# A chunked linear recurrence: each chunk's triangular system solved with N in two fp16 parts instead of one exact fp32 round

### What does this kernel compute?

```python
def _attn_ref(r, k, v, w, a, b) -> np.ndarray:
    B, H, S, D = r.shape
    state = np.zeros((B, H, D, D), dtype=np.float32)
    y = np.zeros_like(r)
    for t in range(S):
        kt, vt, rt = (k[:, :, t], v[:, :, t], r[:, :, t])
        wt, at, bt = (w[:, :, t], a[:, :, t], b[:, :, t])
        y[:, :, t] = np.einsum('bhd,bhde->bhe', rt, state)
        Sa = np.einsum('bhde,bhe->bhd', state, at)
        state_decay = state * wt[:, :, None, :] - np.einsum('bhd,bhe->bhde', Sa, bt)
        state = state_decay + np.einsum('bhd,bhe->bhde', vt, kt)
    return y.astype(np.float32)

def _moe_ref(x, w_gate, w1, w2) -> np.ndarray:
    N, D = x.shape
    E = w_gate.shape[1]
    logits = x @ w_gate
    logits = logits - logits.max()
    P = np.exp(logits)
    for _ in range(8):
        P /= P.sum(1, keepdims=True) + 1e-09
        P /= P.sum(0, keepdims=True) + 1e-09
        P *= N / E
    out = np.zeros((N, D), dtype=np.float32)
    for e in range(E):
        h = np.maximum(x @ w1[e], 0.0)
        ye = h @ w2[e]
        out += P[:, e:e + 1] * ye
    return out.astype(np.float32)

def _moe2_ref(x, w_in, w_out) -> np.ndarray:
    h = x @ w_in
    alpha = 1.0
    g = np.where(h > 0.0, h, alpha * (np.exp(np.minimum(h, 0.0)) - 1.0))
    return (g @ w_out).astype(np.float32)

...
    attn_out = _attn_ref(**attn_kwargs)
    B, H, S, D = attn_out.shape
    x = np.ascontiguousarray(attn_out.transpose(0, 2, 1, 3)).reshape(B * S, H * D)
    x = _moe_ref(x=x, **moe_kwargs)
    return _moe2_ref(x=x, **moe2_kwargs)
```

### Which lines change?

The matrix N is held as two fp16 tiles, n_hi (ScalarE) and n_lo = n_t - n_hi (GpSimd, a new low_part ahead of later_only). The second of the four rounds becomes the exact one and multiplies by both parts, 16 fp16 products of 40 columns. The third and fourth rounds are corrections by n_hi alone. The fp32 round with n_t is gone. After the exact round VectorE does two chained operations, z_new and the remainder zz; after the third round ScalarE copies the scaled correction (correction) for the fourth, and VectorE updates z_new beside it. The fourth round lands in another bank, yps[:, 2, :]. ScalarE copies a_t scaled by 2^14, so that N's fp16 parts and all products carry that scale, and it makes one more copy of the right side (xs). The transposes of the state (state_by_rows) move ahead of y_by_head. The inverse is cut in a quarter, a quarter and a half: two quarters after zz, the half after the solution. The sum for the NaN test is taken over four columns of y's bank in output, except in the last four octets. The final test is scaled accordingly.

```diff
-ROUGH = 2
+NEWS = 3
 BIG = 1e18
 NORM = 0.5
+
+
+SCALE = 2.0 ** 14
+AGAIN = 2.0 ** 6
+FLOOR = 1e-6
 
 
...
+        n_hi = chunk_sb("n_hi", [P, PAIRS, 2, P], F16)
+        n_lo = chunk_sb("n_lo", [P, PAIRS, 2, P], F16)
         ak_t = chunk_sb("ak_t", [P, PAIRS, 2, P])
         rv_t = chunk_sb("rv_t", [P, PAIRS, 2, P])
         rs_t = chunk_sb("rs_t", [P, PAIRS, 2, P])
+        xs = chunk_sb("xs", [P, H, D])
         xf = chunk_sb("xf", [P, H, D])
-        x_b = chunk_sb("x_b", [P, PAIRS, 2, D], BF16)
-        z_b = chunk_sb("z_b", [P, PAIRS, 2, D], BF16)
-        zz = chunk_sb("zz", [P, PAIRS, 4, HP])
-        zf = chunk_sb("zf", [P, PAIRS, 4, HP])
+        x_b = chunk_sb("x_b", [P, H, D], F16)
+        z_b = chunk_sb("z_b", [P, H, D], F16)
+        zz = chunk_sb("zz", [P, H, D], F16)
+        zf = chunk_sb("zf", [P, H, HP])
         mtmp = chunk_sb("mtmp", [P, PAIRS, 2, D])
         mt = chunk_sb("mt", [P, B, PAIRS, P])
         mb = chunk_sb("mb", [P, B, PAIRS, P])
...
@@ -676,6 +685,13 @@
                 mine = own[0:PR].rearrange("p q (o d) -> p o (q d)", o=1).broadcast_to([PR, PAIRS, 2 * D])
                 nc.gpsimd.tensor_tensor(wend[0:PR, bb % 2].rearrange("p i q d -> p i (q d)"), mine, last,
                                         ALU.mult).then_inc(c_wend, 1)
+
+            def low_part(g, bb):
+
+                for q in range(2):
+                    pool.wait_ge(c_nb, 2 * (g * B + bb) + q + 1)
+                    nc.gpsimd.tensor_tensor(n_lo[:, :, q, :], n_t[:, :, q, :], n_hi[:, :, q, :], ALU.subtract)\
+                      .then_inc(c_nlo, 1)
 
             def later_only(tj, g, bb):
 
@@ -704,6 +720,7 @@
             def chunk(g, last=False):
                 for bb in range(B):
                     base = jobs_before(g * B + bb)
+                    low_part(g, bb)
                     later_only(base - 1, g, bb)
...
@@ -985,18 +1002,25 @@
                 o = g * B + bb
                 act.wait_ge(c_nm, 2 * o + 2)
                 for q in range(2):
-                    nc.scalar.activation(n_b[:, :, q, :], n_t[:, :, q, :], ACT.Copy).then_inc(c_nb, 1)
+                    nc.scalar.activation(n_hi[:, :, q, :], n_t[:, :, q, :], ACT.Copy).then_inc(c_nb, 1)
 
             def right_side(g, bb):
 
                 act.wait_ge(c_x, g * B + bb + 1)
-                nc.scalar.activation(x_b[:], pz.rearrange("p (i q d) -> p i q d", i=PAIRS, q=2)[:, :, :, 0:D],
+                nc.scalar.activation(x_b[:], pz.rearrange("p (h d) -> p h d", h=H)[:, :, 0:D],
                                      ACT.Copy, scale=-1.0).then_inc(c_xc, 1)
-                nc.scalar.activation(xf[:], pz.rearrange("p (h d) -> p h d", h=H)[:, :, 0:D],
-                                     ACT.Copy, scale=-1.0).then_inc(c_xc, 1)
-
-            def channels(tj, dst, bank=None):
-                job(tj, dst[0:PR], pairs(PR), bank)
+                for tile, scale in ((xs, -1.0), (xf, -1.0 / SCALE)):
+                    nc.scalar.activation(tile[:], pz.rearrange("p (h d) -> p h d", h=H)[:, :, 0:D],
+                                         ACT.Copy, scale=scale).then_inc(c_xc, 1)
+
+            def channels(tj, dst, bank=None, scale=1.0):
+                job(tj, dst[0:PR], pairs(PR), bank, scale)
+
+            def correction(g, bb):
+
+                act.wait_ge(c_zj, (g * B + bb) * ROUNDS + 3)
+                nc.scalar.activation(z_b[:], pz.rearrange("p (h d) -> p h d", h=H)[:, :, 0:D], ACT.Copy,
+                                     scale=-AGAIN / SCALE).then_inc(c_again, 1)
...
@@ -1014,10 +1038,12 @@
                 if following:
                     previous(tj, *following)
                     channels(tj, v_t)
+                correction(g, bb)
+                if following:
                     if 0 <= g * B + bb - 1 < UPDATES:
                         job(tj, mb[0:PR, (bb - 1) % B, :, 0:PR], lambda bank: pairs(PR)(bank)[:, :, 0:PR])
                     channels(tj, r_t[:, following[1] % 2])
-                    channels(tj, a_t, pw)
+                    channels(tj, a_t, pw, SCALE)
                 else:
                     for t in range(3):
...
             previous(first, 0, 0)
             channels(first, r_t[:, 0])
             channels(first, v_t)
-            channels(first, a_t, pw)
+            channels(first, a_t, pw, SCALE)
             channels(first, b_t)
             channels(first, k_t)
...
+            def solution_pair(p):
+
+                return zf[:, 2 * p:2 * p + 2, :].rearrange("p q d -> p (q d)")
+
+            def solution_by_channels(tj):
+
+                bank = job_bank(tj)
+                for p in range(PAIRS):
+                    ins = nc.tensor.transpose(of_pair(bank, p), solution_pair(p), ident[:])
+                ins.then_inc(c_tj, 1)
...
@@ -1188,14 +1222,16 @@
                                                stop=last and p == PAIRS - 1 and q == 1, skip_group_check=True)
                 return ins
 
-            def rough_by_head(bank, weights, vectors):
+            def rough_by_head(bank, parts, vectors):
 
                 for p in range(PAIRS):
                     for q in range(2):
                         at = p * P + q * HP
-                        ins = nc.tensor.matmul(bank[:, at:at + D], weights[:, p, q, :], vectors[:, p, q, :],
-                                               start=(p == 0 and q == 0), stop=(p == PAIRS - 1 and q == 1),
-                                               skip_group_check=True)
+                        for weights in parts:
+                            ins = nc.tensor.matmul(bank[:, at:at + D], weights[:, p, q, :], vectors[:, 2 * p + q, :],
+                                                   start=(p == 0 and q == 0 and weights is parts[0]),
+                                                   stop=(p == PAIRS - 1 and q == 1 and weights is parts[-1]),
+                                                   skip_group_check=True)
                 return ins
...
@@ -1227,57 +1263,60 @@
                     if not empty:
                         y_state(buf, bb)
                 pe.wait_ge(c_nb, 2 * o + 2)
-                pe.wait_ge(c_xc, 2 * o + 1)
-                rough_by_head(pu, n_b, x_b).then_inc(c_zj, 1)
+                pe.wait_ge(c_xc, 3 * o + 1)
+                rough_by_head(pu, [n_hi], x_b).then_inc(c_zj, 1)
                 if following:
                     w_by_tokens(tj, *following)
                     pe.wait_ge(c_rv[1 - buf], fills(*following) * 3 * 16)
                     slots_by_channels(tj, vp[:, 1 - buf])
                 else:
                     keep_busy(pw, 2)
-                pe.wait_ge(c_za, o * ROUNDS + 1)
-                rough_by_head(pz, n_b, z_b).then_inc(c_zj, 1)
-                pe.wait_ge(c_rvm, 2 * o + 2)
+                pe.wait_ge(c_xc, 3 * o + 3)
+                pe.wait_ge(c_za, o * NEWS + 1)
+                pe.wait_ge(c_nlo, 2 * o + 2)
+                rough_by_head(pz, [n_hi, n_lo], z_b).then_inc(c_zj, 1)
+                if 0 <= o - 1 < UPDATES:
+                    state_by_rows(tj, o - 1)
                 if o in LATE:
                     pe.wait_ge(c_ya, o)
                     y_state(buf, bb)
                 else:
+                    pe.wait_ge(c_rvm, 2 * o + 2)
                     y_by_head(kt[:, buf], rv_t, first=empty)
-                pe.wait_ge(c_za, o * ROUNDS + 2)
-                by_head(pz, n_t, zz, first=True, last=True).then_inc(c_zj, 1)
-                if o in LATE:
-                    y_by_head(kt[:, buf], rv_t)
+                pe.wait_ge(c_za, o * NEWS + 2)
+                rough_by_head(pz, [n_hi], zz).then_inc(c_zj, 1)
                 if not last:
                     for p in range(PAIRS):
                         nc.tensor.matmul(of_pair(pu, p)[0:PR, 0:PR], heads_of(kt[:, buf], p), heads_of(vp[:, buf], p),
                                          start=(p == 0), stop=False, skip_group_check=True)
-                if 0 <= o - 1 < UPDATES:
-                    state_by_rows(tj, o - 1)
-                pe.wait_ge(c_za, o * ROUNDS + 3)
-                rough_by_head(pz, n_b, z_b).then_inc(c_zj, 1)
+                if o in LATE:
+                    pe.wait_ge(c_rvm, 2 * o + 2)
+                    y_by_head(kt[:, buf], rv_t)
+                pe.wait_ge(c_again, o + 1)
+                rough_by_head(yps[:, 2, :], [n_hi], z_b).then_inc(c_zj, 1)
                 if following:
                     by_channels(tj, rp[:, 1 - buf])
                     a_by_channels(tj, *following)
                     a_done = tj.now()
                 else:
                     keep_busy(pw, 2)
-                pe.wait_ge(c_za, o * ROUNDS + 4)
-                slots_by_channels(tj, zf)
+                pe.wait_ge(c_za, o * NEWS + 3)
+                solution_by_channels(tj)
                 sa_done = tj.now()
                 if not following:
                     keep_busy(pw, 2)
                 if not last:
                     for p in range(PAIRS):
```

(99 more changed lines are left out.)

### Where does the old version spend its time?

How to read it: one execution, slowest core, us unless ns; L and a number is a source line. 1 busy time by engine, 2 the same in 40 slices (tenths; PEclk the granted TensorE clock), 3 DMA queues, 4 the chain that set the end, 5 groups by cost and what they waited for, 6 DMA issues and landing times.

```text
span 2154.8 us, 35914 instructions
## 1 busy us (share of the span) xinstructions
PE 2136.5 (99%) x14714; PEld 1931.0 (90%) x14714; DVE 1352.6 (63%) x2430; ACT 803.8 (37%) x1419; POOL 409.5 (19%) x376
## 2 busy tenths in 40 slices
PE   9999999999999999999999999999999999999999
PEld 8899999888889999998998999999999999999898
DVE  7888888753557555555555555555555566766665
ACT  4433333333224333334333343333343333433333
POOL 5433333301232112111111111111111110110100
PEclk9999999999999999999999999999999999999999
DMA  6444434331110000000000000000000000000001
GB/s 104 66 66 66 66 66 66 62 93 35 47 47 1 28 11 18 28 1 28 28 1 28 28 1 28 28 1 28 28 1 27 28 1 28 1 28 27 1 22 52
DMA packets 193781, 70.50 MB, mean 33 GB/s; under 512 B 153424, under 2 KB 189776, under 8 KB 193616
## 3 DMA queue, kind: packets, MB, share of 16 engines
q1 hardware_dynamic: 193616, 68.19, 14.3%
HBM read 60.31 MB, written 7.86 MB: 32 GB/s over the span
## 4 chain that ended last, share of the span: by engine, by line
PE 96%; DVE 2%; ACT 2%; POOL 0%; issue 0%; DVEq 0%; POOLq 0%; ACTq 0%
PE up L1442 19%; PE up L1401 12%; PE yps L1499 9%; PE yps L1500 9%; PE yps L1501 9%; PE up L1449 7%; PE misc L1186 4%; PE yps L1418 4%; PE yps L1416 4%; PE yps L1417 4%; PE yps L1140 3%; PE up L1155 2%; PE up L1113 2%; PE up L1163 1%; PE misc L1179 1%; PE up L1140 1%
## 5 line engine op out<-in xcount | busy, mean ns | idle before, releaser
L1960 DVE SCALAR_TENSOR_TENSOR tok<-yps,prob,tok 128x320 f32<-128x320 f32 x672 | 343.0, 546 | 134.8 <-PE yps L1501 134.6
L1499 PE MATMUL yps<-w2h,hh 128*128 128x320 f32 x1344 | 414.9, 309 | 0.6 <-DVE hl L1943 0.4
L1501 PE MATMUL yps<-w2h,hl 128*128 128x320 f32 x1344 | 415.3, 309 | 0.0
L1500 PE MATMUL yps<-w2l,hh 128*128 128x320 f32 x1344 | 415.2, 309 | 0.0
L898 ACT ACTIVATE up<-up 128x512 f32<-128x512 f32 x252 | 146.7, 582 | 396.8 <-PE up L1442 395.1
L1499 PEld LDWEIGHTS yps<-w2h,hh 128*128 128x128 f32 x1344 | 252.6, 188 | 21.9 <-DVE hl L1943 1.4
L1500 PEld LDWEIGHTS yps<-w2l,hh 128*128 128x128 f32 x1344 | 252.3, 188 | 10.5
L1501 PEld LDWEIGHTS yps<-w2h,hl 128*128 128x128 f32 x1344 | 252.3, 188 | 0.0
L702 POOL TENSOR_TENSOR w1l<-w1l_raw,w1h 128x768 fp32r<-128x768 f32 x68 | 102.9, 1513 | 606.4 <-ACT w1h L807 606.4
L1943 DVE SCALAR_TENSOR_TENSOR hl<-up,hh 128x512 fp32r<-128x512 f32 x168 | 115.4, 687 | 161.5 <-ACT hh L910 161.5
L1943 DVE SCALAR_TENSOR_TENSOR hl<-hl_raw,hh 128x512 fp32r<-128x512 f32 x168 | 117.0, 696 | 147.3 <-ACT hh L910 147.3
(11 more groups left out here) (241 smaller groups left out, 4194.6 us busy)
## 6 DMA issues: line engine op xcount, KB each, us to landing
w2l_raw<-in_moe_w SPq DMA_DIRECT2D x16, 640.0 KB, 5.6
w1l_raw<-in_moe_w SPq DMA_DIRECT2D x32, 256.0 KB, 3.1
xr_raw<-x_dram SPq DMA_DIRECT2D x12, 512.0 KB, 4.0
w1l_raw<-in_moe_w SPq DMA_DIRECT2D x32, 128.0 KB, 3.6
wp<-in_w SPq DMA_DIRECT2D x24, 160.0 KB, 3.1
rp<-in_r SPq DMA_DIRECT2D x24, 160.0 KB, 3.1
vp<-in_v SPq DMA_DIRECT2D x48, 80.0 KB, 3.2
raw<-in_a SPq DMA_DIRECT2D x24, 160.0 KB, 3.6
```

The costliest lines, as they stand in the source:

```text
L1499: nc.tensor.matmul(o, hh[:, tile, c], wh, start=first, stop=False)
L1500: nc.tensor.matmul(o, hh[:, tile, c], wl, start=False, stop=False)
L1501: ins = nc.tensor.matmul(o, hl[:, tile, c], wh, start=False, stop=last)
L1960: nc.vector.scalar_tensor_tensor(out=acc, in0=yps[:, s, 0:DM], scalar=prob_of(blk * NSUB + s, e), in1=acc, op0=ALU.mult, op1=ALU.add).then ...
```

### How long did it take before?

| what | before |
|---|---|
| time, median of 3 runs | 2156.24 us (2155.63 to 2157.1) |
| the profiled execution's own time | 2156.89 us |
| span of its profile | 2154.8 us |
| TensorE matmul busy (PE) | 2136.5 us, 99% |
| TensorE weight load busy (PEld, overlaps PE) | 1931.0 us, 90% |
| VectorE busy (DVE) | 1352.6 us, 63% |
| ScalarE busy (ACT) | 803.8 us, 37% |
| GpSimd busy (POOL) | 409.5 us, 19% |
| chain that ended last | PE 96%, DVE 2%, ACT 2% |
| TensorE's granted clock | 1.0 of full speed over the whole core |

### What happened to the run time?

Run time went down by 1.5%.

The kernel with the change took 2123.07 us (median of 4 runs, 2122.08 to 2124.27) against 2156.15 us before, a ratio of 0.9846 with a 95% interval of 0.9829 to 0.9863.

What follows compares the result with a forecast made beforehand. The prediction took TensorE to bound the recurrence: 4.5 us instead of 5.5 per octet, with 0.15 given back, saves about 0.85 us, times 24 is 20 us. From 2156 us it forecast 2136 us, range 2128 to 2144.

Steps and rivals of the forecast that it cites:

- TensorE bounds the recurrence: In the recurrence, an octet of 18.08 us costs what TensorE must do in it; 24 octets make about 434 us.
- the fp32 round of 1.78 us goes: In each octet's rounds, the fp32 weight loads, from 201.90 to the next group's at 203.68, are taken out.
- The price of a set of 8 fp16 products: In the rounds, 8 products cost 0.28 us; five sets take 1.40 us instead of 2.62, giving TensorE 1.22 us per octet.
- The waits for the answers: Between second round and solution's transposes, 0.2 us of waiting beyond the present one, for zz and the solution.
- a late b: Behind the solution, the half inverse ends 0.15 us later relative to TensorE, so b comes late by that.
- the present wait of 0.22 us: TensorE's existing wait in the rounds; the forecast's 0.2 us of waiting was put beyond it.
- The sum: Per octet, 4.5 us instead of 5.5 and 0.15 given back: about 0.85 us, times 24 is 20 us.
- The end of the recurrence: Behind the last octet, no loss was charged; the feed-forward stages were only to start earlier.
- the strongest way to the other side: GpSimd's low part makes the inverse and b late by 1.1 us more than TensorE gains: about 2182 us; slower 0.02.

### Why the gain was larger than forecast

The change made the kernel faster by 33 us (2156.15 to 2123.07) because the recurrence is bound by TensorE's work in order, and in each of its 24 octets an exact fp32 round of 1.78 us gave way to fp16 products. With everything of the change kept but the exact round back in fp32, the kernel took 2156.43 us against 2156.76 before: this round is the whole gain, and the rest of the change adds up to about nothing. The forecast of 20 us had the mechanism right and two terms of its sum too large, the price of the added products and, above all, the waits; a third, the loss at the recurrence's end, it put at nothing. Point by point:

- **That TensorE bounds the recurrence** was right. With 8 more fp16 products per octet in the kernel after, the octet grew by 0.21 us, which is 5 us in all, and the time by about 6 us, one of them from a low clock that lasted longer at the recurrence's end. With 0.48 us more work on VectorE between the rounds, the octet stayed at 16.54 us and the ratio to before stayed within 0.0003.
- **That the fp32 round of 1.78 us goes** was right, and the cause is its type, not its width. The old kernel with 40 columns instead of 128 in that round still spent 1.78 us on it (2154.88 against 2157.09 us). It is recorded as 16 loads of fp32 weights, 111 ns apart; a product with fp16 weights follows the last after 26 ns. That it is the loads that set the pace is a reading and not shown by a run of its own. Two other fp32 groups fit it: 8 loads of 104 columns took 0.75 us, 94 ns each, and 16 loads of 64 columns 0.85 us without the idle time, 53 ns each. A third shows that the columns are not the whole of it: 16 loads of 128 columns on only 40 rows took 0.89 us (211.46 to 212.35 before), 56 ns each. The Trainium skill, page "TensorE: Matmul & The Clock Gate", section "LDWEIGHTS (loading the stationary operand)", gives columns divided by 1.2 as nanoseconds, which is 107 for 128 columns. The trace has 111, close to it. The same page, section "Weight-path perf modes — Fast Weight Load (FWL) and DoubleRow", says that loads of 128 weights that are not fp32 are split into four parallel chunks. The drop from 111 to 26 ns would fit that; the section itself gives a measured speed-up of about two on trn2, where the spacing here fell by a factor of 4.3, and no run here shows the split by itself.
- **The price of a set of 8 fp16 products** was the first term that was mis-sized. The prediction took the 0.28 us of the weight loads' row. That row's duration ends with the last load's own 0.1 us, which overlaps the next group. By spacing one more set costs 0.20 us; doubling the third round raised it from 0.20 to 0.40. The two added sets, and a fourth round that takes 0.27 us where it took 0.19, cost 0.36 us per octet (0.09 for the second round's new set, 0.19 for the third round, 0.08) where 0.56 were charged. This is 0.20 us per octet, 5 us in all.
- **The waits for the answers** were the second and larger error. The prediction added 0.2 us of waiting for the remainder and the solution, and 0.15 us for a late b. The trace after shows neither: VectorE's last update of z ended 0.06 us before TensorE reached the transposes that use it, and b's transposes came 2.57 us behind those, against 2.58 before. The update came only just in time: when 0.48 us more work on VectorE made it 0.07 us later, the transposes came 0.08 us later. That still cost nothing, because TensorE waits for ScalarE's copy of the transposed solution right behind them anyway (0.23 us, then 0.18). On top of it, the present wait of 0.22 us for the correction was counted as staying. It is gone, and the transposes of the state, which stood ahead of it and were moved, take 0.49 us where they and the wait took 0.63. This is 0.35 and 0.14 us per octet, 12 us in all.
- **The sum**: 0.85 forecast, plus 0.20, 0.35 and 0.14, is 1.54 us per octet, the measured 18.08 to 16.54. Times 24 it is 37 us. Both errors pointed the same way; the next one pointed the other way, so the forecast missed by less than these two terms alone would have made it.
- **The end of the recurrence** was put at nothing. The change moves the long part of the final test ahead of the last octet's first update, where TensorE waits for it. TensorE stood still for 2.5 us; 0.8 us after it had started again its granted clock fell to 0.50, the 1.2 GHz level, for 3.4 us, and was 1.00 again behind. Without that part of the test the wait was gone, the clock stayed at 1.00, and the last octet's stretch up to the feed-forward stage was 3.4 us shorter. So 37 less 3.4 is 33.6 us, where the spans of the two profiles differ by 33.9.
- **GpSimd's new subtractions**, the strongest way to the other side, did no harm. They take 1.17 us each, twice per octet, and GpSimd's idle time before wfull fell from 39.9 to 12.7 us in all. But the inverse's last part began 0.26 us behind the solution's transposes, against 0.21 before, and b's transposes, which need it, came no later.

### What carries over to other kernels?

Where the products are small, price a matmul group by the spacing to the next group's start, not by the duration of its rows. Ask what the weights' type costs before what the width costs. Splitting an fp32 weight matrix into two 16-bit parts paid here although it doubled the products, because 16 products with fp16 weights took 0.41 us and 8 with fp32 weights 1.78 us in a stretch that TensorE bounds. Before adding waits to a sum, lay the dependent engine's operations beside TensorE's remaining work and see which ends later. Look also at whether a wait that stands there anyway would swallow a late answer, and look at the last iteration by itself, where there is less other work to hide behind.

### What did the runs show of the hardware?

- Eight fp32 products with 128x128 weights took 1.78 us with 128 streamed columns and 1.78 us with 40. They are recorded as 16 loads of 111 ns spacing. Eight loads of fp32 weights of 104 columns were 94 ns apart, sixteen of 64 columns 53 ns, and sixteen of 128 columns on 40 rows 56 ns.
- Eight fp16 products with 128x128 weights and 40 columns took 0.20 us by spacing in the third round, behind an idle time of 0.17 us, and 0.27 us in the fourth, which follows another group at once; sixteen took 0.41 us, 26 ns each.
- After a standstill of TensorE of 2.5 us and 0.8 us of work the granted clock was 0.50 (the 1.2 GHz level) for 3.4 us; in another run of nearly the same program, after the same standstill, it was 0.50 for 6.8 us. With the standstill cut to 0.17 us it stayed at 1.00. With the clock low for most of their time, 8 products took 1.89 us instead of 1.16.
